# Joint high and low parts in a linear-attention and two-layer kernel: fewer, larger DMAs in another order

## The chip, the cores and the metric

One core of a Trainium2 chip runs the whole program. The metric is the device time of one execution in microseconds (us); the median of several executions is compared.

## The reference, cut to what matters

```python
# attention: batch 4, 8 heads, 768 positions, head dimension 48
for t in range(S):
    state = alpha[:, :, t, :, None] * state + einsum('bhd,bhe->bhde', k[:, :, t], v[:, :, t])
    y[:, :, t] = einsum('bhd,bhde->bhe', q[:, :, t], state)
x = y.transpose(0, 2, 1, 3).reshape(3072, 384)
h = x @ w_in                                  # 384 -> 2048, first layer
x = (h * tanh(softplus(h))) @ w_out           # 2048 -> 384
h = x @ w_in2                                 # second layer, other weights
out = (h * cos(h)) @ w_out2
```

## The kernel before, in words

**Layers.** Tokens are taken in six blocks of 512 (128 positions of each of four batches). A block passes through 16 pieces of the hidden dimension, so there are 96 tiles a layer and 192 steps and a few more. In step s TensorE computes the first product of tile s (L585: nine matmuls of 128x512) and the second product of tile s-3 (L608: nine more). Each product is made in three parts, since float32 numbers are split in a high part and a low part: high by high, weight-low by high, high by low. So x, g and the weights all exist as a `_hi` and a `_lo` array. ScalarE makes the activation (L720) and the high part of g (L713); GpSimd makes its low part (L1020). In steps 1 to 12 ScalarE and VectorE also split the weight pieces of the first layer (L658, L898), which SP loads with `load_w` (L317) into four raw buffers.

**Attention.** There are 24 chunks: 6 blocks by 4 batches, 128 positions each. Chunks 0 to 3 are computed at the start. Each later chunk c is "visited" by TensorE at the start of a step: steps 3, 7, 10 and 13 for chunks 4 to 7, then every fourth step (17, 21, 25, 29 for chunks 8 to 11, and so on). A visit consists of the state update `halves_update` (L493, from the turned keys `kd_t` and the values), `inner` (L536), the scores of the next chunk `scores` (L467, from its decayed keys and queries) and `from_states` (L552), and then the step's products follow. The y of block j's chunks has to be in x before the block starts: chunks 4 to 7 are x of steps 16 to 31, chunks 8 to 11 that of steps 32 to 47, and so on.

**The way of a chunk.** SP loads alpha (L295), q and k (L303) and v (L310) of chunk c+2 in the step that visits chunk c, each of the first two as two DMAs of 48 rows (heads of even and of odd number; the second half of the partitions starts at row 64). Two steps later VectorE scans alpha backwards (`shrink`, L810) and forwards (`grow`, L821); GpSimd multiplies the keys (L1027) and the queries (L1034) and decays the state (L1042). VectorE then turns the keys in 32x32 blocks (`turn_keys`, L836) one step later, SP sends the blocks to memory in four DMAs (`send_blocks`, L332) and, in the next step, fetches them back in four others, in pieces of 128 bytes, as `kd_t` (`load_keys`, L338).

**The way of y.** A visit leaves y in a PSUM pair. ScalarE copies it as `y_hi` (L681), VectorE takes the rest as `y_lo` (L892). y has 48 rows per head at partitions 0 and 64; x wants them dense, so `pack` moves each of `y_hi` and `y_lo` by six DMAs inside SBUF to `x_hi` and `x_lo` (L347 to L351).

**The order on SP.** All DMAs are issued by SP, in an order written out by hand; an instruction that waits holds up what is behind it. In one step:

```python
if turned_at(s - 1) is not None:
    load_keys(turned_at(s - 1))
c = values_at(s)
if c is not None:
    pack(c, y_hi, x_hi, xhi_ready, xhi_in)
...     # loads of chunk c + 2
...     # pack of y_lo, load_w, stores
if turned_at(s) is not None:
    send_blocks(turned_at(s))
```

TensorE's first product in step 16, 32, 48, 64 and 80 waits for the 24 DMAs of `x_hi` before the six high matmuls, and for those of `x_lo` before the last three. `load_w` of a piece waits until the piece four before has been split.

Of the kernel before, what the change touches and what calls it, by code (L numbers as in the profile page):

```python
# [120 lines left out]
def program(nc, aqk_in, v_in, w_in, mid, turned, out):  # L121
    with ExitStack() as ctx:
# [3 lines left out]
        def sem(name):  # L126
            return ctx.enter_context(nc.semaphore(name))
# [3 lines left out]
        w_raw = sb("w_raw", [P, RAWS, WCOLS])  # L131
        x_hi = sb("x_hi", [P, 2, KT, NT], F32R)
        x_lo = sb("x_lo", [P, 2, KT, NT], F32R)
        x_out = sb("x_out", [P, KT, NT])
# [20 lines left out]
        probs = sb("probs", [P, 2, PAIRS, P])  # L155
        kd_t = sb("kd_t", [P, 2, PAIRS, P])
        state = sb("state", [P, BATCH, PAIRS, D])
        mid_state = sb("mid_state", [P, PAIRS, D])
        y_hi = sb("y_hi", [P, PAIRS, P], F32R)
        y_lo = sb("y_lo", [P, PAIRS, P], F32R)  # L160
        ident = sb("ident", [P, P])
# [90 lines left out]
        inner_done = sem("inner_done")  # L252
        xhi_in = sem("xhi_in")
        xlo_in = sem("xlo_in")
        mid_ready = sem("mid_ready")
# [24 lines left out]

        by_token = turned.rearrange("(j r) i e -> r j i e", j=4)

# [3 lines left out]
        def _(sp):  # L286
            def load_a(c):
                if c >= 4:
                    sp.wait_ge(growth_ready, c - 3)
                for i in (1, 0):  # L290
                    if c == 0 and i == 0:
                        sp.wait_ge(a_pad, 1)
                    if 1 <= c < 4 and i == 0:
                        sp.wait_ge(a_pads, c)
                    sp.dma_start(a_of(c)[64 * i:64 * i + D, :], aqk_in[c, i, :, 0:AW]).then_inc(a_in_sem[c % 4], 16)  # L295

            def load_qk(c):
                if c >= BATCH:
                    sp.wait_ge(y_done, c - 3 if c < 6 else c - 1)
                for i in (1, 0):  # L300
                    if c < BATCH and i == 0:
                        sp.wait_ge(qk_pad, c + 1)
                    sp.dma_start(qk_of(c)[64 * i:64 * i + D, :],  # L303
                                 aqk_in[c, i, :, AW:AW + QK]).then_inc(qk_in_sem[qk_buffer(c)], 16)

# [14 lines left out]
            def load_pads():  # L320

                for i in range(2):
                    sp.dma_start(qk_own[i][P - 16:P, QK // 2:QK],
                                 aqk_in[0, 0, 0:16, AW:AW + QK // 2]).then_inc(pad_in, 16)

            def send_blocks(c):
                sp.wait_ge(blocks_ready, c - BATCH - 1)
                if c > BATCH + 2:
                    sp.wait_ge(kdt_in[(c - 1) % 2], kdt_loads(c - 1))
                for i in range(4):  # L330
                    rows = slice(32 * i, 32 * i + 32)
                    sp.dma_start(by_token[:, :, i, :], blocks_turned[rows, :, :]).then_inc(blocks_out, 16)  # L332

            def load_keys(c):
                sp.wait_ge(blocks_out, 64 * (c - BATCH - 1))
                sp.wait_ge(upd_done, c - 1)
                for i in range(4):
                    sp.dma_start(kd_t[:, c % 2, :, 32 * i:32 * i + 32],  # L338
                                 turned[:, i, :].rearrange("s (a d) -> s a d", a=PAIRS)).then_inc(kdt_in[c % 2], 16)

            def pack(c, y, x, ready, landed):

                j, b = c // BATCH, c % BATCH
                sp.wait_ge(ready, c + 1)
                to, y = x[:, j % 2, :, b * P:(b + 1) * P].bitcast(F32), y[:, :, :].bitcast(F32)
                for i in range(2):
                    sp.dma_start(to[D * i:D * i + D, :, :], y[64 * i:64 * i + D, 0:KT, :]).then_inc(landed, 16)  # L347
                sp.dma_start(to[96:128, 0, :], y[0:32, KT, :]).then_inc(landed, 16)
                sp.dma_start(to[96:112, 1, :], y[32:D, KT, :]).then_inc(landed, 16)
                sp.dma_start(to[112:128, 1, :], y[64:80, KT, :]).then_inc(landed, 16)  # L350
                sp.dma_start(to[96:128, 2, :], y[80:64 + D, KT, :]).then_inc(landed, 16)  # L351

# [9 lines left out]
            def step(s):  # L362
                if turned_at(s - 1) is not None:
                    load_keys(turned_at(s - 1))
                c = values_at(s)
                if c is not None:
                    pack(c, y_hi, x_hi, xhi_ready, xhi_in)
                if c is not None and c + 2 < CHUNKS:
                    load_a(c + 2)
                    load_qk(c + 2)  # L370
                    load_v(c + 2)
                if c is not None:
                    pack(c, y_lo, x_lo, xlo_ready, xlo_in)
# [51 lines left out]
        def _(pe):  # L425
# [131 lines left out]
            def first_product(s):  # L557
# [11 lines left out]
                if f == 0 and 0 < j < BLOCKS:  # L569
                    pe.wait_ge(xhi_in, 96 * BATCH * j)  # L570
                elif f == 0:
                    pe.wait_ge(xhi_ready, x_done(j))
# [5 lines left out]
                for wp, xp in ((w_hi, x_hi), (w_lo, x_hi), (w_hi, x_lo)):  # L578
                    if f == 0 and xp is x_lo:
                        if 0 < j < BLOCKS:  # L580
                            pe.wait_ge(xlo_in, 96 * BATCH * j)
                        else:
                            pe.wait_ge(xlo_ready, x_done(j))
                    for k in range(KT):
# [68 lines left out]
        def _(act):  # L653
# [148 lines left out]
        def _(dve):  # L802
            def shrink(c):
                dve.wait_ge(a_in_sem[c % 4], 32 * (c // 4 + 1))
                if c >= 2:
# [18 lines left out]
            def keys(c):  # L824
                dve.wait_ge(qk_in_sem[qk_buffer(c)], 32 * qk_loads(c))
                after = suffix[0:ROWS, c % 2, 1:AW + 1].rearrange("p (a t) -> p a t", a=PAIRS)
# [3 lines left out]
            def turn_keys(c):  # L830
# [3 lines left out]
                if c > BATCH + 2:  # L834
                    dve.wait_ge(blocks_out, 64 * (c - BATCH - 2))
                nc.vector.transpose(blocks_turned.rearrange("p j (a d) -> p a j d", a=PAIRS),  # L836
                                    k_of(c).rearrange("p a (j d) -> p a j d", j=4)).then_inc(blocks_ready, 1)

            def queries(c):
                dve.wait_ge(qk_in_sem[qk_buffer(c)], 32 * qk_loads(c))  # L840
                dve.wait_ge(growth_ready, c + 1)
# [43 lines left out]
            def keep_y_lo(c):  # L885
                dve.wait_ge(xhi_ready, c + 1)
                if c > BATCH:
                    dve.wait_ge(xlo_in, 96 * (c - BATCH))
                for here, rows, half in ((0, slice(0, ROWS), 0), (0, slice(64, ROWS), 1), (64, slice(0, D), 1)):
# [44 lines left out]
            def step(s):  # L934
# [9 lines left out]
                if c is not None:  # L944
# [64 lines left out]
        def _(pool):  # L1009
# [13 lines left out]
            def keys(c):  # L1023
                pool.wait_ge(qk_in_sem[qk_buffer(c)], 32 * qk_loads(c))
                pool.wait_ge(suffix_ready, c + 1)
# [4 lines left out]
            def queries(c):  # L1030
                pool.wait_ge(qk_in_sem[qk_buffer(c)], 32 * qk_loads(c))
                pool.wait_ge(growth_ready, c + 1)
# [41 lines left out]
            split_w(0)  # L1074
            split_w(2)
            prepare(4)
            for s in range(STEPS):
# [49 lines left out]
```

## Time and profile before

| | us |
|---|---|
| median of 3 runs | 893.93 (893.64 to 895.12) |
| the profiled execution | 895.97 |
| its span, first to last instruction | 894.2 |
| TensorE busy in it | 865.1 |
| VectorE, ScalarE, GpSimd busy | 435.2, 416.0, 339.1 |
| mean granted TensorE clock | 0.986 of full |

The span is what the trace covers; some 1.8 us of the execution lie around it. TensorE is busy for 97% of the span, so its idle stretches are few and can be read one by one. The first 210 us hold nearly all of them: attention's chunks 4 to 11 are computed there beside the first layer. From about 420 us on there is no attention left.

### The profile page before, as it was taken

What the parts mean: (1) busy time and instruction counts of PE and PEld (TensorE: products, weight loads), DVE (VectorE), ACT (ScalarE), POOL (GpSimd) and SP (SyncE); (2) the same over time, 40 slices, a digit from 0 to 9 for tenths busy, and PEclk for the clock granted to TensorE, in tenths of its full rate; (3) what the DMA queues carried; (4) which work ended last, traced back from release to release, by engine and by line L of the source; (5) the groups of instructions that cost most, each with busy time, mean ns of one, the idle gap of its engine ahead of it and who ended that gap; (6) DMA issues with size and microseconds to landing.
All of it is one profiled execution on the core that took longest, in us unless ns stands there. A gap on an engine that the chain in (4) does not pass through costs nothing.

```text
span 894.2 us, 16109 instructions
## 1 busy us (share of the span) xinstructions
PE 865.1 (97%) x6294; PEld 713.4 (80%) x6294; DVE 435.2 (49%) x689; ACT 416.0 (47%) x733; POOL 339.1 (38%) x271
## 2 busy tenths in 40 slices
PE   8898699999999999999999999999999999999998
PEld 7676578877888887888888788888888888888886
DVE  8783423233332443420023666566666565666664
ACT  3543223323333332333345755665655565656554
POOL 3342234444444455442355423232323232323233
PEclk9998799999999999999999999999999999999999
DMA  8645545444444534541043200200200200100000
GB/s 221 196 134 132 126 93 131 104 106 118 95 96 94 141 91 92 126 91 29 36 134 96 89 1 0 71 1 1 70 1 1 71 1 1 71 1 1 36 1 36
DMA packets 84812, 65.66 MB, mean 73 GB/s; under 512 B 45792, under 2 KB 70368, under 8 KB 84736
## 3 DMA queue, kind: packets, MB, share of 16 engines
q1 hardware_dynamic: 84736, 64.63, 27.6%
q8 instruction: 50, 0.82, 0.4%
q14 instruction: 26, 0.21, 0.1%
HBM read 42.57 MB, written 14.16 MB: 63 GB/s over the span
## 4 chain that ended last, share of the span: by engine, by line
PE 80%; SPq 8%; DMA 5%; DVE 4%; issue 2%; ACT 1%; POOL 1%; ACTq 0%; DVEq 0%; POOLq 0%
PE low L608 38%; PE low L585 27%; PE pair L585 10%; DMA turned<-probs 2%; DMA shared<-aqk_in 2%; SPq L347 1%; SPq L338 1%; SPq L332 1%; PE pair L552 1%; DVE growth L821 1%; PE pair L536 1%; PE low L493 1%; DVE suffix L810 1%; PE low L467 1%; SPq L295 1%
## 5 line engine op out<-in xcount | busy, mean ns | idle before, releaser
L1020 POOL TENSOR_TENSOR g_lo<-g,g_hi 128x512 fp32r<-128x512 f32 x192 | 255.5, 1331 | 474.6 <-ACT g_hi L713 474.6
L608 PE MATMUL low<-g_hi,w_hi 128*128 128x512 f32 x576 | 225.1, 391 | 0.3 <-DVE x_out L914 0.3
L608 PE MATMUL low<-g_hi,w_lo 128*128 128x512 f32 x576 | 224.8, 390 | 0.0
L713 ACT ACTIVATE g_hi<-g 128x512 fp32r<-128x512 f32 x192 | 120.6, 628 | 118.5 <-PE low L608 117.7
L608 PE MATMUL low<-g_lo,w_hi 128*128 128x512 f32 x576 | 166.3, 390 | 0.0
L608 PEld LDWEIGHTS low<-g_hi,w_hi 128*128 128x128 f32 x576 | 108.4, 188 | 24.1 <-DVE x_out L914 0.7
L608 PEld LDWEIGHTS low<-g_lo,w_hi 128*128 128x128 f32 x576 | 108.5, 188 | 22.8
L608 PEld LDWEIGHTS low<-g_hi,w_lo 128*128 128x128 f32 x576 | 108.4, 188 | 22.6
L585 PE MATMUL low<-x_hi,w_hi 128*128 128x512 f32 x432 | 126.2, 401 | 0.0
L585 PE MATMUL low<-x_lo,w_hi 128*128 128x512 f32 x432 | 122.6, 392 | 2.2 <-DMA x_lo<-y_lo 2.2
L585 PE MATMUL low<-x_hi,w_lo 128*128 128x512 f32 x432 | 122.5, 392 | 0.0
L720 ACT ACTIVATE g<-low 128x512 f32<-128x512 f32 x96 | 57.4, 598 | 123.8 <-PE low L585 123.8
L921 DVE TENSOR_SCALAR shared<-shared 128x512 f32<-128x512 f32 x96 | 42.3, 440 | 138.0 <-ACT shared L727 138.0
L585 PEld LDWEIGHTS low<-x_lo,w_hi 128*128 128x128 f32 x432 | 81.3, 189 | 20.4 <-DMA x_lo<-y_lo 3.4
L585 PEld LDWEIGHTS low<-x_hi,w_lo 128*128 128x128 f32 x432 | 82.1, 190 | 17.8
L585 PEld LDWEIGHTS low<-x_hi,w_hi 128*128 128x128 f32 x432 | 80.4, 190 | 17.7 <-issue 0.3
L810 DVE TENSOR_TENSOR_SCAN suffix<-shared,first_one 112x516 f32<-112x516 f32 x24 | 31.7, 1321 | 80.4 <-DMA shared<-aqk_in 80.3
L925 DVE SCALAR_TENSOR_TENSOR shared<-shared,top 128x512 f32<-128x512 f32 x96 | 65.9, 687 | 3.3
L727 ACT ACTIVATE shared<-low 128x512 f32<-128x512 f32 x48 | 28.7, 598 | 79.8 <-PE low L585 79.8
L727 ACT ACTIVATE shared<-pair 128x512 f32<-128x512 f32 x48 | 28.7, 598 | 74.3 <-PE pair L585 74.3
L740 ACT ACTIVATE shared<-shared 128x512 f32<-128x512 f32 x96 | 60.8, 633 | 3.0
L734 ACT ACTIVATE shared<-shared 128x512 f32<-128x512 f32 x96 | 59.9, 624 | 0.3 <-DVE shared L925 0.2
(110 smaller groups left out, 920.1 us busy)
## 6 DMA issues: line engine op xcount, KB each, us to landing
w_raw<-w_in SPq DMA_DIRECT2D x32, 384.0 KB, 3.5
shared<-aqk_in SPq DMA_DIRECT2D x44, 192.0 KB, 3.7
v_sb<-v_in SPq DMA_DIRECT2D x24, 256.0 KB, 4.0
shared<-aqk_in SPq DMA_DIRECT2D x48, 96.8 KB, 2.4
turned<-probs SPq DMA_DIRECT2D x72, 64.0 KB, 1.8
kd_t<-turned SPq DMA_DIRECT2D x72, 64.0 KB, 2.4
mid<-x_out SPq DMA_DIRECT2D x6, 768.0 KB, 3.5
shared<-mid SPq DMA_DIRECT2D x6, 768.0 KB, 5.6
```

The source lines that it names most:

```text
L295: sp.dma_start(a_of(c)[64 * i:64 * i + D, :], aqk_in[c, i, :, 0:AW]).then_inc(a_in_sem[c % 4], 16)
L585: mm = nc.tensor.matmul(bank, wp[:, f, k * P:(k + 1) * P], xp[:, j % 2, k, :], start=(n == 0), stop=(n == 3 * KT - 1))
L608: mm = nc.tensor.matmul(acc[m], wp[:, f, DM + m * P:DM + (m + 1) * P], gp[:, tile % GB, :], start=(f == 0 and n == 0), stop=(f == FT - 1 a ...
L713: nc.scalar.activation(g_hi[:, tile % GB, :], g[:, tile % GB, :], ACT.Copy).then_inc(ghi_ready, 1)
L720: nc.scalar.activation(g[:, tile % GB, :], h_of(tile), ACT.Mish).then_inc(g_ready, 1)
L727: nc.scalar.activation(u[:, tile % 2, :], h_of(tile), ACT.Identity, scale=1.0 / TWO_PI).then_inc(u_ready, 1)
L734: nc.scalar.activation(here, here, ACT.Abs).then_inc(abs_ready, 1)
L740: nc.scalar.activation(here, here, ACT.Sin, scale=-1.0, bias=TWO_PI / 4).then_inc(r_ready, 1)
L810: nc.vector.tensor_tensor_scan(after[:, 0:AW][:, ::-1], a_of(c)[0:ROWS, ::-1], first_one[0:ROWS, ::-1], 1.0, ALU.mult, ALU.add).then_inc(s ...
L921: nc.vector.tensor_scalar(un, un, ROUND, ROUND, ALU.add, ALU.subtract).then_inc(um_ready, 1)
L925: nc.vector.scalar_tensor_tensor(tn, un, -C2, part, ALU.mult, ALU.add).then_inc(w_ready, 1)
L1020: nc.gpsimd.tensor_tensor(g_lo[:, tile % GB, :], g[:, tile % GB, :], g_hi[:, tile % GB, :].bitcast(F32), ALU.subtract).then_inc(glo_ready, 1)
```

## The change

The high and the low part of x lie side by side in one array, and so do those of y, so six DMAs move both. Alpha, q and k come with 16 rows of padding between the halves, so a later chunk takes one DMA for alpha, one for q and k and one for v. The blocks of turned keys are sent in one DMA, with the pair index innermost, and come back in four, in pieces of 512 bytes. On SP the loads of chunk c+2 stand ahead of chunk c's y DMAs. Semaphores follow: one, `x_in`, stands for both parts. VectorE turns the keys ahead of the weight split of the same step, and GpSimd waits once, at the start, for the queries of chunk 4.

```diff
-        x_hi = sb("x_hi", [P, 2, KT, NT], F32R)
-        x_lo = sb("x_lo", [P, 2, KT, NT], F32R)
+        x_parts = sb("x_parts", [P, 2, KT, 2, NT], F32R)
+        x_hi, x_lo = x_parts[:, :, :, 0, :], x_parts[:, :, :, 1, :]
...
-        kd_t = sb("kd_t", [P, 2, PAIRS, P])
+        kd_rows = sb("kd_rows", [P, 2, PAIRS * P])
+        kd_t = kd_rows[:, :, :].rearrange("s i (d a) -> s i a d", a=PAIRS)
...
-        y_hi = sb("y_hi", [P, PAIRS, P], F32R)
-        y_lo = sb("y_lo", [P, PAIRS, P], F32R)
+        y_parts = sb("y_parts", [P, PAIRS, 2, P], F32R)
+        y_hi, y_lo = y_parts[:, :, 0, :], y_parts[:, :, 1, :]
...
-        by_token = turned.rearrange("(j r) i e -> r j i e", j=4)
+        by_token = turned.rearrange("(i r) j e -> j r i e", r=32)
...
             def load_a(c):
                 if c >= 4:
                     sp.wait_ge(growth_ready, c - 3)
+                if c >= BATCH:
+                    sp.dma_start(a_of(c)[0:ROWS, :], aqk_in[c, :, 0:AW]).then_inc(a_in_sem[c % 4], 16)
+                    return
...
             def load_qk(c):
                 if c >= BATCH:
                     sp.wait_ge(y_done, c - 3 if c < 6 else c - 1)
+                    sp.dma_start(qk_of(c)[0:ROWS, :], aqk_in[c, :, AW:AW + QK]).then_inc(qk_in_sem[qk_buffer(c)], 16)
+                    return
...
-                for i in range(4):
-                    rows = slice(32 * i, 32 * i + 32)
-                    sp.dma_start(by_token[:, :, i, :], blocks_turned[rows, :, :]).then_inc(blocks_out, 16)
+                sp.dma_start(turned, blocks_turned).then_inc(blocks_out, 16)
 
             def load_keys(c):
-                sp.wait_ge(blocks_out, 64 * (c - BATCH - 1))
+                sp.wait_ge(blocks_out, 16 * (c - BATCH - 1))
                 sp.wait_ge(upd_done, c - 1)
-                for i in range(4):
-                    sp.dma_start(kd_t[:, c % 2, :, 32 * i:32 * i + 32],
-                                 turned[:, i, :].rearrange("s (a d) -> s a d", a=PAIRS)).then_inc(kdt_in[c % 2], 16)
-
-            def pack(c, y, x, ready, landed):
+                for j in range(4):
+                    sp.dma_start(kd_rows[32 * j:32 * j + 32, c % 2, :].rearrange("r (i e) -> r i e", i=4),
+                                 by_token[j]).then_inc(kdt_in[c % 2], 16)
+
+            def pack(c):
 
                 j, b = c // BATCH, c % BATCH
-                sp.wait_ge(ready, c + 1)
-                to, y = x[:, j % 2, :, b * P:(b + 1) * P].bitcast(F32), y[:, :, :].bitcast(F32)
+                sp.wait_ge(xlo_ready, c + 1)
+                to, y = x_parts[:, j % 2, :, :, b * P:(b + 1) * P].bitcast(F32), y_parts[:, :, :, :].bitcast(F32)
                 for i in range(2):
-                    sp.dma_start(to[D * i:D * i + D, :, :], y[64 * i:64 * i + D, 0:KT, :]).then_inc(landed, 16)
-                sp.dma_start(to[96:128, 0, :], y[0:32, KT, :]).then_inc(landed, 16)
...
+                    sp.dma_start(to[D * i:D * i + D, :, :, :].rearrange("d k n t -> d (k n) t"),
+                                 y[64 * i:64 * i + D, 0:KT, :, :].rearrange("d k n t -> d (k n) t")).then_inc(x_in, 16)
+                sp.dma_start(to[96:128, 0, :, :], y[0:32, KT, :, :]).then_inc(x_in, 16)
...
                 c = values_at(s)
-                if c is not None:
-                    pack(c, y_hi, x_hi, xhi_ready, xhi_in)
                 if c is not None and c + 2 < CHUNKS:
                     load_a(c + 2)
                     load_qk(c + 2)
                     load_v(c + 2)
                 if c is not None:
-                    pack(c, y_lo, x_lo, xlo_ready, xlo_in)
+                    pack(c)
...
                 if f == 0 and 0 < j < BLOCKS:
-                    pe.wait_ge(xhi_in, 96 * BATCH * j)
+                    pe.wait_ge(x_in, 96 * BATCH * j)
...
             def keep_y_hi(c):
                 act.wait_ge(y_done, c + 1)
                 if c > BATCH:
-                    act.wait_ge(xhi_in, 96 * (c - BATCH))
-                    act.wait_ge(xlo_ready, c)
+                    act.wait_ge(x_in, 96 * (c - BATCH))
...
-                nc.vector.transpose(blocks_turned.rearrange("p j (a d) -> p a j d", a=PAIRS),
+                nc.vector.transpose(blocks_turned.rearrange("p j (d a) -> p a j d", a=PAIRS),
                                     k_of(c).rearrange("p a (j d) -> p a j d", j=4)).then_inc(blocks_ready, 1)
...
                     keep_y_lo(c)
+                if turned_at(s) is not None:
+                    turn_keys(turned_at(s))
                 piece = split_at(s)
                 if piece is not None and lo_owner(piece) == 1:
                     split_w(piece)
...
-                if turned_at(s) is not None:
-                    turn_keys(turned_at(s))
...
             split_w(0)
             split_w(2)
+            pool.wait_ge(qd_ready, BATCH + 1)
             prepare(4)
```

## Rows read from the trace of the kernel before

**Rows 1.** The page, busy us, share of the span, instructions.

```profile
PE 865.1 (97%) x6294; PEld 713.4 (80%) x6294; DVE 435.2 (49%) x689; ACT 416.0 (47%) x733; POOL 339.1 (38%) x271
```

**Rows 2.** Waits of TensorE: line, releaser, us in total, times, longest.

```profile
PE low L493 <- DMA kd_t<-turned: 9.5, 2, 7.8
```

**Rows 3.** TensorE's instructions in time: start, us, line, shapes, idle before.

```profile
75.57 0.25 PE L493 MATMUL low<-v_sb,kd_t 64*64 64x48 f32 x2
...
80.79 0.34 PE L467 MATMUL low<-shared 48*64 48x64 f32 x1 [4.09 <-issue]
...
88.82 0.84 PE L585 MATMUL low<-x_hi,w_hi 128*128 128x512 f32 x3
...
96.53 0.61 PE L608 MATMUL low<-g_lo,w_hi 128*128 128x512 f32 x2
104.94 0.34 PE L493 MATMUL low<-v_sb,kd_t 64*64 64x48 f32 x2 [7.79 <-DMA kd_t<-turned]
...
113.74 0.84 PE L585 MATMUL low<-x_hi,w_hi 128*128 128x512 f32 x3
...
127.88 0.25 PE L493 MATMUL low<-v_sb,kd_t 64*64 64x48 f32 x2 [1.74 <-DMA kd_t<-turned]
...
197.92 0.84 PE L585 MATMUL low<-x_hi,w_hi 128*128 128x512 f32 x3
...
201.61 0.97 PE L585 MATMUL low<-x_lo,w_hi 128*128 128x512 f32 x3 [2.16 <-DMA x_lo<-y_lo]
```

**Rows 4.** Stretches: us, PE, PEld, DVE, ACT, POOL busy, clock, DMA, GB/s.

```profile
82.00:88.00 6.00, 6.00 (x46) 4.76 (x39) 2.38 (x6) 2.20 (x5) 0.39 (x1) 0.60 0.49 169
...
202.00:208.00 6.00, 6.00 (x140) 4.65 (x138) 0.52 (x2) 1.23 (x2) 2.57 (x3) 0.72 0.39 75
```

**Rows 5.** SP's DMA issues in time: start, us, line, arrays, count.

```profile
84.03 1.32 SPq L347 DMA_DIRECT2D x_hi<-y_hi  x2
...
87.94 1.04 SPq L295 DMA_DIRECT2D shared<-aqk_in  x2
...
95.00 1.85 SPq L332 DMA_DIRECT2D turned<-probs  x4
101.00 2.12 SPq L338 DMA_DIRECT2D kd_t<-turned  x4
...
196.50 1.31 SPq L347 DMA_DIRECT2D x_lo<-y_lo  x2
```

**Rows 6.** VectorE's and GpSimd's instructions in time: start, us, idle before.

```profile
77.36 1.23 DVE L821 TENSOR_TENSOR_SCAN growth<-shared,first_inv 112x516 f32<-112x516 f32 x1
...
84.04 1.29 DVE L892 TENSOR_TENSOR y_lo<-pair,y_hi 112x256 fp32r<-112x256 f32 x3 [0.77 <-ACT y_hi L681]
88.31 0.96 DVE L898 TENSOR_TENSOR w_lo<-w_raw,w_hi 128x768 fp32r<-128x768 f32 x1 [2.97 <-ACT w_hi L658]
...
98.86 2.15 DVE L821 TENSOR_TENSOR_SCAN growth<-shared,first_inv 112x516 f32<-112x516 f32 x1
...
186.85 1.29 DVE L892 TENSOR_TENSOR y_lo<-pair,y_hi 112x256 fp32r<-112x256 f32 x3 [0.56 <-ACT y_hi L681]
...
78.38 1.19 POOL L1027 TENSOR_TENSOR shared<-shared,suffix 112x512 f32<-112x512 f32 x1 [4.71 <-DMA shared<-aqk_in]
79.52 1.17 POOL L1034 TENSOR_TENSOR shared<-shared,growth 112x512 f32<-112x512 f32 x1
```

**Rows 7.** The page, DMA issues: count, KB each, median us to landing.

```profile
shared<-aqk_in SPq DMA_DIRECT2D x44, 192.0 KB, 3.7
...
x_lo<-y_lo SPq DMA_DIRECT2D x40, 72.0 KB, 3.4
out<-x_out SPq DMA_DIRECT2D x3, 256.0 KB, 2.4
```

**Rows 8.** VectorE's growth scan of chunk 4, as in rows 6.

```profile
31.44 2.79 DVE L821 TENSOR_TENSOR_SCAN growth<-shared,first_inv 112x516 f32<-112x516 f32 x1
```

**Rows 9.** TensorE in chunk 9's state update: stretch, us, busy, clock, DMA.

```profile
146.40:146.83 0.43, 0.43 (x30) 1.00 0.56 229
```

More of the change, by code:

```diff
@@ L252, in program @@
         inner_done = sem("inner_done")
-        xhi_in = sem("xhi_in")
-        xlo_in = sem("xlo_in")
+        x_in = sem("x_in")
         mid_ready = sem("mid_ready")
@@ L294, in load_a @@
                         sp.wait_ge(a_pads, c)
-                    sp.dma_start(a_of(c)[64 * i:64 * i + D, :], aqk_in[c, i, :, 0:AW]).then_inc(a_in_sem[c % 4], 16)
+                    rows = slice(64 * i, 64 * i + D)
+                    sp.dma_start(a_of(c)[rows, :], aqk_in[c, rows, 0:AW]).then_inc(a_in_sem[c % 4], 16)
             def load_qk(c):
@@ L299, in load_qk @@
                     sp.wait_ge(y_done, c - 3 if c < 6 else c - 1)
+                    sp.dma_start(qk_of(c)[0:ROWS, :], aqk_in[c, :, AW:AW + QK]).then_inc(qk_in_sem[qk_buffer(c)], 16)
+                    return
                 for i in (1, 0):
-                    if c < BATCH and i == 0:
+                    if i == 0:
                         sp.wait_ge(qk_pad, c + 1)
-                    sp.dma_start(qk_of(c)[64 * i:64 * i + D, :],
-                                 aqk_in[c, i, :, AW:AW + QK]).then_inc(qk_in_sem[qk_buffer(c)], 16)
+                    rows = slice(64 * i, 64 * i + D)
+                    sp.dma_start(qk_of(c)[rows, :], aqk_in[c, rows, AW:AW + QK]).then_inc(qk_in_sem[c], 16)
             def load_v(c):
@@ L323, in load_pads @@
                     sp.dma_start(qk_own[i][P - 16:P, QK // 2:QK],
-                                 aqk_in[0, 0, 0:16, AW:AW + QK // 2]).then_inc(pad_in, 16)
+                                 aqk_in[0, 0:16, AW:AW + QK // 2]).then_inc(pad_in, 16)
             def send_blocks(c):
@@ L348, in pack @@
-                sp.dma_start(to[96:128, 0, :], y[0:32, KT, :]).then_inc(landed, 16)
-                sp.dma_start(to[96:112, 1, :], y[32:D, KT, :]).then_inc(landed, 16)
-                sp.dma_start(to[112:128, 1, :], y[64:80, KT, :]).then_inc(landed, 16)
-                sp.dma_start(to[96:128, 2, :], y[80:64 + D, KT, :]).then_inc(landed, 16)
+                    sp.dma_start(to[D * i:D * i + D, :, :, :].rearrange("d k n t -> d (k n) t"),
+                                 y[64 * i:64 * i + D, 0:KT, :, :].rearrange("d k n t -> d (k n) t")).then_inc(x_in, 16)
@@ L353, in load_x2 @@
+                sp.dma_start(to[96:128, 0, :, :], y[0:32, KT, :, :]).then_inc(x_in, 16)
+                sp.dma_start(to[96:112, 1, :, :], y[32:D, KT, :, :]).then_inc(x_in, 16)
+                sp.dma_start(to[112:128, 1, :, :], y[64:80, KT, :, :]).then_inc(x_in, 16)
+                sp.dma_start(to[96:128, 2, :, :], y[80:64 + D, KT, :, :]).then_inc(x_in, 16)
             def load_x2(j):
@@ L578, in first_product @@
                 for wp, xp in ((w_hi, x_hi), (w_lo, x_hi), (w_hi, x_lo)):
[L579 to L583, printed above, removed]
+                    if f == 0 and xp is x_lo and not 0 < j < BLOCKS:
+                        pe.wait_ge(xlo_ready, x_done(j))
                     for k in range(KT):
@@ L803, in shrink @@
             def shrink(c):
-                dve.wait_ge(a_in_sem[c % 4], 32 * (c // 4 + 1))
+                dve.wait_ge(a_in_sem[c % 4], 32 + 16 * (c // 4))
                 if c >= 2:
@@ L824, in keys @@
             def keys(c):
-                dve.wait_ge(qk_in_sem[qk_buffer(c)], 32 * qk_loads(c))
+                dve.wait_ge(qk_in_sem[qk_buffer(c)], 16 + 16 * qk_loads(c))
                 after = suffix[0:ROWS, c % 2, 1:AW + 1].rearrange("p (a t) -> p a t", a=PAIRS)
@@ L834, in turn_keys @@
                 if c > BATCH + 2:
-                    dve.wait_ge(blocks_out, 64 * (c - BATCH - 2))
-                nc.vector.transpose(blocks_turned.rearrange("p j (a d) -> p a j d", a=PAIRS),
+                    dve.wait_ge(blocks_out, 16 * (c - BATCH - 2))
+                nc.vector.transpose(blocks_turned.rearrange("p j (d a) -> p a j d", a=PAIRS),
                                     k_of(c).rearrange("p a (j d) -> p a j d", j=4)).then_inc(blocks_ready, 1)
             def queries(c):
-                dve.wait_ge(qk_in_sem[qk_buffer(c)], 32 * qk_loads(c))
+                dve.wait_ge(qk_in_sem[qk_buffer(c)], 16 + 16 * qk_loads(c))
                 dve.wait_ge(growth_ready, c + 1)
@@ L886, in keep_y_lo @@
                 dve.wait_ge(xhi_ready, c + 1)
-                if c > BATCH:
-                    dve.wait_ge(xlo_in, 96 * (c - BATCH))
                 for here, rows, half in ((0, slice(0, ROWS), 0), (0, slice(64, ROWS), 1), (64, slice(0, D), 1)):
@@ L1023, in keys @@
             def keys(c):
-                pool.wait_ge(qk_in_sem[qk_buffer(c)], 32 * qk_loads(c))
+                pool.wait_ge(qk_in_sem[qk_buffer(c)], 16 + 16 * qk_loads(c))
                 pool.wait_ge(suffix_ready, c + 1)
@@ L1030, in queries @@
             def queries(c):
-                pool.wait_ge(qk_in_sem[qk_buffer(c)], 32 * qk_loads(c))
+                pool.wait_ge(qk_in_sem[qk_buffer(c)], 16 + 16 * qk_loads(c))
                 pool.wait_ge(growth_ready, c + 1)
@@ L1090, in with_gap, with in_rows @@
         return np.concatenate([np.zeros((CHUNKS, 2, D, PAIRS, 1), np.float32), x], axis=4)
-    def flat(x):
-        return x.reshape(CHUNKS, 2, D, -1)
+    def in_rows(x, pad):
+        x = x.reshape(CHUNKS, 2, D, -1)
+        return np.concatenate([x[:, 0], np.full((CHUNKS, 64 - D, x.shape[3]), pad, np.float32), x[:, 1]], axis=1)
     def values_of(x):
@@ L1112 @@
         "aqk_in": np.ascontiguousarray(np.concatenate(
-            [flat(with_gap(by_chunk(alpha))), flat(by_chunk(q)), flat(by_chunk(k))], axis=3)),
+            [in_rows(with_gap(by_chunk(alpha)), 1.0), in_rows(by_chunk(q), 0.0), in_rows(by_chunk(k), 0.0)], axis=2)),
         "v_in": values_of(v),
```

## The prediction, made before the changed kernel ran

> **What bounds the kernel now.** I read the page first: TensorE is busy for 865.1 of 894.2 us [rows 1]. [...] Next I read the waits by engine, for TensorE: the largest is the turned keys [rows 2]. Then I listed TensorE's instructions in order of time. It stands still four times for long in the part that the change touches [rows 3]: 4.09 us before the scores of chunk 7 (step 10), 7.79 us before the update of chunk 7 (step 13), 1.74 us before that of chunk 8 (step 17), 2.16 us in step 32 for the low part of x. In steady stretches between them TensorE never waits. After a long stop the granted clock falls to half for a while: 0.60 of full over 82 to 88 us and 0.72 over 202 to 208 us [rows 4]. That is a second price of a stop.
>
> So the question is which wait ends last at each of the four stops, and what comes next once it is gone.
>
> **Chunk 7's turned keys (step 13), the largest stop.** SP's queue sets it [rows 5]. The y DMAs of chunk 6 start at 84.03, take 3.9 us for six issues, then come the loads of chunk 8 (87.94), six more y DMAs, a weight load, and only at 95.00 the four DMAs that send the turned blocks. They have landed at 101.00, when the four key loads are issued, and the keys are there at 104.94. The changed queue: the loads come first; six y DMAs, not twelve, start when y_lo is there, at 84.04 + 1.29 = 85.3 [rows 6], and end at 89.2 if each costs what it costs now. The weight load waits for the low split at 88.31 + 0.96 = 89.3 [rows 6], then one send is issued at about 89.8. One DMA of 256 KB out of SBUF takes 2.4 us now when alone [rows 7]; with a weight load and y DMAs ahead of it I allow up to the 6.0 us that the four needed (95.00 to 101.00). So it lands between 92.2 and 95.8, and the keys 3.9 us later (101.00 to 104.94 now), at 96.1 to 99.7. TensorE arrives at 96.53 + 0.61 = 97.14 [rows 3].
>
> What is late next? The same visit also needs the scores of chunk 8, whose queries GpSimd multiplies after VectorE's growth scan. That scan ends at 98.86 + 2.15 = 101.0 [rows 6] and the queries take 1.17 us, so they are ready at 102.3 with or without the change: this chain starts from ScalarE's and VectorE's splits of a weight piece in step 12, which follow TensorE's own steps. Step 10 already shows a visit bound by this chain: it lasts from 75.57 to 88.82, 13.25 us with its first step, while step 13 lasts from 97.14 to 113.74, 16.60 us [rows 3]. I take step 13 to become like step 10: **-3.35 us**. The bounds: -2.2 if the half clock lasts as long as it does now, -6.5 if it does not fall at all.
>
> **Step 10 itself: nothing.** Its queue story looks the same: keys 7 were multiplied at 78.38, after 4.71 us of waiting for the load [rows 6], and the change brings that load some 5 us earlier, since the six y DMAs ahead of it (3.9 us) go behind it and four sends become one. But the growth scan of chunk 7 starts at 77.36 only, and the keys at about 77.2 then run beside it. A scan with GpSimd at work beside it took 2.15 us, one alone 1.23 [rows 6]. Scan to 79.5, queries to 80.7: the 80.69 of now. The stop and its half clock stay: **0 us** (bounds -0.9, if keys and scan don't disturb each other, and +0.3).
>
> **Chunk 8's keys (step 17): -1.74 us.** The chain before it is late by the same queue. With step 13's visit 3.35 us earlier, its send goes out with one issue about 7 us after the values and its keys land about 5 us before they are wanted. Bounds: -1.74 and -1.0.
>
> **Step 32: -3.84 us.** The low y DMAs of chunk 11 were issued from 196.50 [rows 5], after loads that were themselves behind the key loads, and TensorE stopped for 2.16 us; the 6 us at clock 0.72 [rows 4] cost 0.28 x 6 = 1.68 more. Changed: y_lo is there at 186.85 + 1.29 = 188.1, six issues to 192.0, landing 3.4 us behind (the worst median of a y DMA now [rows 7]): 195.4. The new wait asks for both halves before the high products, so its deadline is 197.92, not 199.4 [rows 3]: 2.5 us of slack. The same slack holds at the other four block starts, which have no stop now. Bounds: -3.84 and 0.
>
> **The start: -0.5 us.** GpSimd now waits for the queries of chunk 4 before it decays the state and takes g_lo. Those stand behind it; nobody wants them for the next steps. In return the growth scan of chunk 4 need not take 2.79 us [rows 8] but 1.23 as alone. The queries come 2.4 us sooner, yet the mask of chunk 4 also sits behind a weight split that waits for ScalarE, so I keep 0.5. Bounds: 0 and -2.5 (stop gone and a half clock after it too).
>
> **What costs nothing.** Loads with 16 rows of padding are 17% larger; a load of 192 KB lands in 3.7 us [rows 7] and they now start earlier by more than that. Turning the keys ahead of a weight split in VectorE's queue moves 0.7 us of work by one place; the weight load on SP stands ahead of the send anyway. Keeping y_hi now waits for both halves of the chunk before, which landed about 5 us earlier.
>
> **The one unknown price** is the layout of the turned keys. Pairs now lie innermost, so TensorE loads kd_t with a step of 16 bytes between columns, and VectorE writes the transpose so. No row of before reads or writes so. The nearest is the update's stretch with dense keys: 0.43 us per visit at full clock [rows 9], 20 visits. No cost: 0. If its weight loads take twice the time and it is they that set the pace: 20 x 0.43 = +8.6 us. [...]
> [...]
>
> **Sum.** 3.35 + 1.74 + 3.84 + 0.5 = 9.43 us. The profiled execution took 895.97 us, so 886.5; it is 2.0 us above the median of the runs, 893.93, so against that **884.5 us**. About 0.2% (1.8 us) is what a measurement can tell from no change.
>
> **Rivals.**
> 1. *Strided keys cost.* The stretch doubles, as above: 884.5 + 8.6 = 893.1. [...] Against: the updates' matmuls run side by side on parts of the array, and a column need not be the pace. At a third more it is 887.4; at three times, 901.7. Chance 0.25 (range 889 to 898).
> 2. *Slower: y late at the block starts.* If a merged y DMA with twice the pieces costs twice the issue, 1.3 us and not 0.65, y of a block's last chunk is issued 3.9 us later and lands at 199.3 against 197.92: 1.4 us, plus about 1.7 of half clock, at each of five block starts: +15.5. Step 32's old stop is replaced by it, so 893.9 - 3.35 - 1.74 - 0.5 - 3.84 + 15.5 = 900.0. It decides from 2.5 us of extra issue and landing together. Against: the issues with 144 pieces (84.03, two of them) are hardly dearer than those with 32 of the same six. Chance 0.07.
> 3. *Keys of chunk 7 still late.* If the send and key loads crawl behind the weight load, beyond 101.3, step 13 wins less than 2: 887 to 890. Chance 0.08.
> 4. *Step 10's stop goes too*, because I have its last wait wrong: 4.09 + about 3 of half clock more: 877.4. Chance 0.05.
> My forecast, 881 to 888: 0.55.
>
> **How the numbers follow.** Below 881 lie 0.04; above 893.5 lie rival 2 and nearly half of rival 1, with other mishaps about 0.16. So 881 to 893.5 leaves out 0.2. Faster: 0.55 + 0.08 + 0.05 and about 0.05 of rival 1 = 0.73. Same 0.12, slower 0.15.
>
> **What the profile after would show.** Right: TensorE's wait for kd_t under 2.5 us in total and the visit of step 13 led by a stop of about 4 us before L467's scores; still a stop of about 4 us in step 10; no stop in steps 17 and 32; SP free before each visit; the update's stretch 0.4 us. Wrong: a stretch of 0.8 us or more (rival 1), stops at steps 16, 32, 48, 64, 80 for DMAs of y (rival 2), y issues well over 0.65 us, or no stop at step 10 (rival 4).

## The result and the profile after

The changed kernel takes 892.9 us (median of 12 runs, 891.59 to 893.46); the kernel before, run beside it, 894.51 us (12 runs). The ratio is 0.9978, interval 0.9968 to 0.9987: 0.22% faster, some 2 us, where 9.4 us (1.05%) was forecast. 892.9 lies inside the stated range, near its upper end, but the forecast change was more than four times the measured one.

The page of the changed kernel, and TensorE's waits there (line, releaser, total us, times, longest):

```profile
PE 873.0 (98%) x6294; PEld 724.1 (81%) x6294; DVE 439.5 (49%) x689; ACT 418.9 (47%) x733; POOL 333.6 (37%) x271
...
PE low L470 <- issue: 7.8, 3, 3.7
PE low L496 <- DVE probs L859: 2.9, 1, 2.9
```

Against [rows 1] and [rows 2], two kinds of stop are gone as foreseen: TensorE waits neither for the turned keys nor for x. Its idle time is 10.7 us less (span minus busy time, 29.1 and now 18.4 us), but it is *busy* 7.9 us longer, with the same 6294 matmuls. That is the first thing to see: most of the gain went not into a new wait but into the work itself.

TensorE's instructions in order of time, changed kernel (start, us, line, shapes, idle before), the ones that answer to [rows 3]:

```profile
75.97 0.32 PE L496 MATMUL low<-v_sb,kd_rows 64*64 64x48 f32 x2
81.33 0.33 PE L470 MATMUL low<-shared 48*64 48x64 f32 x1 [3.75 <-issue]
89.32 0.84 PE L585 MATMUL low<-x_parts,w_hi 128*128 128x512 f32 x3
97.62 0.32 PE L496 MATMUL low<-v_sb,kd_rows 64*64 64x48 f32 x2
102.93 0.33 PE L470 MATMUL low<-shared 48*64 48x64 f32 x1 [3.70 <-issue]
110.39 0.84 PE L585 MATMUL low<-x_parts,w_hi 128*128 128x512 f32 x3
122.72 0.32 PE L496 MATMUL low<-v_sb,kd_rows 64*64 64x48 f32 x2
...
194.57 0.84 PE L585 MATMUL low<-x_parts,w_hi 128*128 128x512 f32 x3
```

Step 13 now runs from 97.62 to 110.39, 12.77 us, and looks like step 10 (75.97 to 89.32): a stop of 3.7 us before the scores, none before the update. Before it took 16.60 [rows 3], so it won 3.8. Step 17's stop is gone, and step 32 starts at 194.57 and runs through. Chunk 8's update starts 5.16 us earlier than before (122.72 against 127.88).

What set step 13 is read from VectorE and GpSimd (split of a weight, backward scan, growth scan, then GpSimd's keys and queries):

```profile
97.00 0.96 DVE L895 TENSOR_TENSOR w_lo<-w_raw,w_hi 128x768 fp32r<-128x768 f32 x1 [3.12 <-ACT w_hi L658]
97.88 1.22 DVE L809 TENSOR_TENSOR_SCAN suffix<-shared,first_one 112x516 f32<-112x516 f32 x1
...
99.35 2.16 DVE L820 TENSOR_TENSOR_SCAN growth<-shared,first_inv 112x516 f32<-112x516 f32 x1
...
99.25 1.18 POOL L1024 TENSOR_TENSOR shared<-shared,suffix 112x512 f32<-112x512 f32 x1 [3.59 <-DVE suffix L809]
101.65 1.18 POOL L1031 TENSOR_TENSOR shared<-shared,growth 112x512 f32<-112x512 f32 x1 [1.23 <-DVE growth L820]
```

The queries end at 102.83, TensorE goes on at 102.93. And SP's queue in step 10, which answers to [rows 5]:

```profile
85.91 1.27 SPq L351 DMA_DIRECT2D x_parts<-y_parts  x2
...
90.49 0.38 SPq L336 DMA_DIRECT2D turned<-probs  x1
94.25 1.76 SPq L342 DMA_DIRECT2D kd_rows<-turned  x4
```

The send is issued at 90.49 (95.00 before), the key loads at 94.25 (101.00 before). The two y DMAs of 288 pieces each cost 1.27 us of issue together, two of 144 pieces 1.31 to 1.32 [rows 5]: twice the data at the same price.

Now the loss. Chunk 9's update, one stretch at full clock (us, busy of each engine, clock, DMA share, GB/s), against [rows 9], and the weight loads of the updates by their form (busy us, mean ns of one), of the changed kernel:

```profile
141.70:142.48 0.78, 0.78 (x30) 0.76 (x30) 0.00 (x0) 0.59 (x1) 0.00 (x0) 1.00 0.00 0
...
L496 PEld LDWEIGHTS low<-v_sb,kd_rows 64*64 64x64 f32 x160 | 20.6, 210 | 9.8 <-issue 9.4 <-DMA kd_rows<-turned 0.4
L496 PEld LDWEIGHTS low<-v_sb,kd_rows 64*48 64x48 f32 x160 | 15.8, 180 | 0.0
...
L835 DVE STREAM_TRANSPOSE probs<-shared 128x512 f32<-128x512 f32 x18 | 19.8, 1098 | 67.0 <-POOL shared L1024 67.0
```

The same weight loads and the transpose of the kernel before:

```profile
L493 PEld LDWEIGHTS low<-v_sb,kd_t 64*64 64x64 f32 x160 | 11.2, 139 | 18.5 <-DMA kd_t<-turned 10.4 <-issue 8.2
L493 PEld LDWEIGHTS low<-v_sb,kd_t 64*48 64x48 f32 x160 | 9.0, 124 | 0.0
L836 DVE STREAM_TRANSPOSE probs<-shared 128x512 f32<-128x512 f32 x18 | 12.8, 709 | 18.9 <-POOL shared L1027 14.5 <-DMA turned<-probs 4.3
```

And the first update matmuls of chunk 9's visit with the step's first product behind it, before and then changed:

```profile
146.43 0.25 PE L493 MATMUL low<-v_sb,kd_t 64*64 64x48 f32 x2
...
148.40 0.98 PE L585 MATMUL low<-x_hi,w_hi 128*128 128x512 f32 x3
```

```profile
141.72 0.32 PE L496 MATMUL low<-v_sb,kd_rows 64*64 64x48 f32 x2
...
144.18 0.96 PE L585 MATMUL low<-x_parts,w_hi 128*128 128x512 f32 x3
```

Sixteen more columns cost 15 ns before (124 to 139) and 30 ns now (180 to 210): each column takes twice the time, 1.9 ns and not 0.94. The update's stretch grew from 0.43 to 0.78 us, by 0.35, and a whole visit without stops from 1.97 to 2.46 us, by 0.49. The other 0.14 us lies right behind the stretch, in `inner`, beside whose first matmuls (from 142.48) the last weight loads of the update still run (from 142.54 and 142.55): its scores start 0.62 us after `inner` and not 0.48. Sixteen visits, chunks 8 to 23, carry this in full: 16 x 0.49 = 7.8 us.

### The profile page after: what moved, and what is told of

Read it like the earlier page. It is cut to its first block, busy times and chain, and to the rows that moved or that the text cites. A ratio compares the mean times of both kernels' runs of the same rounds, so it can differ in the third digit from the quotient of the medians.

```text
span 891.4 us, 15876 instructions
## 1 busy us (share of the span) xinstructions
PE 873.0 (98%) x6294; PEld 724.1 (81%) x6294; DVE 439.5 (49%) x689; ACT 418.9 (47%) x733; POOL 333.6 (37%) x271
## 4 chain that ended last, share of the span: by engine, by line
PE 94%; DVE 2%; issue 2%; ACT 1%; POOL 0%; DMA 0%; ACTq 0%; DVEq 0%; POOLq 0%
PE low L608 43%; PE low L585 33%; PE pair L585 11%; PE low L496 2%; PE pair L555 1%; PE pair L539 1%; PE low L470 1%; DVE suffix L809 1%; DVE w_lo L895 1%; DVE growth L820 0%; DMA shared<-aqk_in 0%; PE low L523 0%; PE top L515 0%; PE low L515 0%; PE top L470 0%
## 5 line engine op out<-in xcount | busy, mean ns | idle before, releaser
L1017 POOL TENSOR_TENSOR g_lo<-g,g_hi 128x512 fp32r<-128x512 f32 x192 | 252.9, 1317 | 494.0 <-ACT g_hi L712 493.8
L585 PE MATMUL low<-x_parts,w_hi 128*128 128x512 f32 x864 | 247.1, 395 | 0.0
L585 PEld LDWEIGHTS low<-x_parts,w_hi 128*128 128x128 f32 x864 | 162.1, 190 | 34.6
L585 PE MATMUL low<-x_parts,w_lo 128*128 128x512 f32 x432 | 122.8, 393 | 0.0
L585 PEld LDWEIGHTS low<-x_parts,w_lo 128*128 128x128 f32 x432 | 81.9, 190 | 17.5
L585 PE MATMUL pair<-x_parts,w_hi 128*128 128x512 f32 x288 | 80.8, 389 | 0.0
L585 PEld LDWEIGHTS pair<-x_parts,w_hi 128*128 128x128 f32 x288 | 54.1, 188 | 11.2
L835 DVE STREAM_TRANSPOSE probs<-shared 128x512 f32<-128x512 f32 x18 | 19.8, 1098 | 67.0 <-POOL shared L1024 67.0
```

What stands on the lines that cost most here:

```text
L585: mm = nc.tensor.matmul(bank, wp[:, f, k * P:(k + 1) * P], xp[:, j % 2, k, :], start=(n == 0), stop=(n == 3 * KT - 1))
L835: nc.vector.transpose(blocks_turned.rearrange("p j (d a) -> p a j d", a=PAIRS), k_of(c).rearrange("p a (j d) -> p a j d", j=4)).then_inc(b ...
L1017: nc.gpsimd.tensor_tensor(g_lo[:, tile % GB, :], g[:, tile % GB, :], g_hi[:, tile % GB, :].bitcast(F32), ALU.subtract).then_inc(glo_ready, 1)
```

## The experiments

Theory S: the 16-byte step between the columns of the turned keys ate the gain, and all else went about as forecast. Rivals: the merged arrays or DMAs disturb TensorE; or the start, or SP, lost it.

**1. Three steps of the columns, all else equal.** The changed kernel with the old route of the keys (four sends, four loads), and the pairs interleaved by one, two or four:

```diff
+INNER = 1            # 2, 4 in the other two
-        kd_t = kd_rows[:, :, :].rearrange("s i (d a) -> s i a d", a=PAIRS)
+        kd_parts = kd_rows[:, :, :].rearrange("s i (b m a) -> s i b a m", a=INNER, m=P)
...
-                sp.dma_start(turned, blocks_turned).then_inc(blocks_out, 16)
+                for i in range(4):
+                    rows = slice(32 * i, 32 * i + 32)
+                    sp.dma_start(by_token[:, :, i, :], blocks_turned[rows, :, :]).then_inc(blocks_out, 16)
```

> The changed kernel, but the turned keys lie densely again (a step of 4 bytes between the columns that TensorE loads), which takes the old route to memory and back: four sends, four loads in pieces of 128 bytes. Theory S (the 16-byte step is what ate the gain): the update's stretch falls from 0.76 to 0.40 us and a visit from 2.46 to 1.97 us, 20 times, so about 9 to 10 us less than the changed kernel: 883 to 885 us. Rival R (the visits are longer because the shared arrays or the larger DMAs disturb TensorE's reads): the stretch stays near 0.76 us and the time near 893 us. Rival Q (the old route's six more microseconds on SP bring stops back at step 13 or 32): stretch 0.40 us but stops for kd or x, 886 to 890 us.

> As keys_step4, but two pairs interleaved: a step of 8 bytes between columns, pieces of 256 bytes on the way back; the transpose is written as two instructions. [...] Rival P (the price grows with the step, in proportion): stretch about 0.52 us, some 3 us slower than keys_step4.

> As keys_step4, but all four pairs interleaved, as in the change (16 bytes between columns), still with four sends and four loads on the old order of memory. Theory S: stretch 0.76 us, visit 2.46 us, the transpose 1.10 us and not 0.71, time within 1 us of the changed kernel, about 893. Rival R: the same as keys_step4.

| step between columns | us (median) | ratio to before, interval |
|---|---|---|
| 4 bytes | 884.33 | 0.9877 (0.9860 to 0.9894) |
| 8 bytes | 884.75 | 0.9882 (0.9863 to 0.9900) |
| 16 bytes | 892.38 | 0.9968 (0.9955 to 0.9982) |

The weight loads of 64 columns in the three, and the transposes (in the second kernel two of half the size), in that order:

```profile
L503 PEld LDWEIGHTS low<-v_sb,kd_rows 64*64 64x64 f32 x160 | 11.1, 138 | 10.9 <-issue 6.3 <-DMA kd_rows<-turned 3.4 <-ACT kd_rows L671 1.2
L842 DVE STREAM_TRANSPOSE probs<-shared 128x512 f32<-128x512 f32 x18 | 12.8, 710 | 54.4 <-POOL shared L1031 54.4
```

```profile
L503 PEld LDWEIGHTS low<-v_sb,kd_rows 64*64 64x64 f32 x160 | 11.5, 139 | 10.3 <-issue 6.3 <-DMA kd_rows<-turned 2.8 <-ACT kd_rows L671 1.2
L843 DVE STREAM_TRANSPOSE probs<-shared 128x256 f32<-128x256 f32 x36 | 13.9, 424 | 57.5 <-POOL shared L1033 57.4
```

```profile
L503 PEld LDWEIGHTS low<-v_sb,kd_rows 64*64 64x64 f32 x160 | 20.6, 210 | 12.0 <-issue 9.4 <-DMA kd_rows<-turned 2.6
...
L842 DVE STREAM_TRANSPOSE probs<-shared 128x512 f32<-128x512 f32 x18 | 19.7, 1096 | 61.8 <-POOL shared L1031 61.8
```

A step of 8 bytes is free within the noise, one of 16 costs 8.05 us. So S holds, and the price sets in between the two. It does not grow in proportion to the step (rival P); a step beyond 16 bytes was not run. The shared arrays and the y DMAs cost TensorE nothing (rival R): all three have them, and with dense keys a visit takes 1.97 us, as before. With two four-byte columns in 16 bytes the loads keep their pace (139 ns against 138 for 64 columns), with one in 16 bytes they take 210 ns, and each column twice the time.

Two things come with these kernels. With dense keys and the old route, a stop for the keys of chunk 7 is back in step 13 (2.9 us, rival Q in part), and the stop before the scores there is 0.4 us and not 3.7. And the kernel with 16 bytes and the old route (892.38 us) is no slower than the changed kernel (892.9): the route for which the layout was made, one send, bought nothing that can be measured.

**2. The layout alone, put into the kernel before.**

```diff
-        kd_t = sb("kd_t", [P, 2, PAIRS, P])
+        kd_rows = sb("kd_rows", [P, 2, PAIRS * P])
+        kd_t = kd_rows[:, :, :].rearrange("s i (d a) -> s i a d", a=PAIRS)
```

> The kernel before with one part of the change alone: pairs innermost in the turned keys (16 bytes between the columns that TensorE loads; the way back goes in pieces of 512 bytes, still four sends and four loads). Theory S: each visit from chunk 8 on is 0.49 us longer, 16 times, and the visits before it by a few tenths: 8 to 9 us slower than before, ratio 1.009 to 1.010. Rival T (the larger pieces bring the keys sooner and pay part of it back at steps 13 and 17): 5 to 7 us slower.

Measured: 897.15 us against 894.18, 3.0 us by the medians, and by the ratio 1.0019 (1.0002 to 1.0036) 1.7 us. Both expectations missed: the price is far smaller here. Its visits are as long as in the changed kernel, 2.45 us from chunk 9 on, and its last visit starts 3.2 us later than before's (415.10 against 411.88), not the 7.4 that the fifteen visits ahead of it would add. The trace says where the rest went. Step 32, with TensorE's products there:

```profile
199.18 0.84 PE L608 MATMUL low<-g_lo,w_hi 128*128 128x512 f32 x3
199.86 0.84 PE L585 MATMUL low<-x_hi,w_hi 128*128 128x512 f32 x3
200.54 0.84 PE L585 MATMUL low<-x_hi,w_lo 128*128 128x512 f32 x3
201.50 0.96 PE L585 MATMUL low<-x_lo,w_hi 128*128 128x512 f32 x3
```

Of the stop of 2.16 us some 0.3 is left (the products start every 0.68 us, the low ones 0.96 behind the last), and the clock does not fall (1.00 over 202 to 208 us, 0.72 before). The low part of x is there at 201.50, about when it was before (201.61); TensorE wants it 1.9 us later, so most of the 3.8 us of step 32 are not paid. How much of this the slower visits do alone is not shown: in this execution the send of chunk 12's keys, ahead of the y DMAs in SP's queue, also went faster (3.1 us from its issue to the key loads, 5.0 before). Chunk 8's update starts 1.4 us earlier (126.45), but that is lost again, as its visit falls in part in a stretch of half clock (0.58 of full over 128 to 129 us, 0.50 over 129 to 131) and takes 3.1 us, and chunk 9's starts 0.6 us late. Where SP's queue was late, the slower TensorE waited less for it; the two prices did not simply add.

**3. GpSimd's wait at the start.** Removed from the changed kernel, then from the kernel with dense keys:

```diff
-            pool.wait_ge(qd_ready, BATCH + 1)
```

> The changed kernel without GpSimd's wait for the queries of chunk 4. Theory W (this wait only moves GpSimd's work from beside the growth scan to beside the weight splits, which the mask of chunk 4 stands behind): chunk 4's visit starts about 0.5 to 1 us earlier than 39.31 and the time falls by as much, 892 us. Rival: the later start comes from the strided keys of chunks 0 to 4 alone; then removing the wait costs up to 1 us or changes nothing.

> keys_step4 (dense keys, old route of the keys) also without GpSimd's wait. Theory: the two prices are separate and add: 8.05 for the step of 16 bytes and 3.3 for the wait, so 884.3 - 3.3 = 881.0 us; chunk 4's visit starts near 37 us with no fall of the clock behind it. Rival: the wait costs only beside strided keys (start of chunks 0 to 3 slower); then 884 us again.

With strided keys: 889.63 us, ratio 0.9942 (0.9924 to 0.9961), 3.3 us faster than the changed kernel by the medians; chunk 4's visit starts at 37.65, not 39.31, and the clock does not fall behind it (1.00 over 38 to 44 us, against 0.72). That is theory W's direction, but more than its 0.5 to 1 us. With dense keys: 884.34 us, the same as with the wait (884.33): the expected sum of the two missed. VectorE in the changed kernel and then in the one without the wait shows what the wait trades:

```profile
31.96 1.22 DVE L820 TENSOR_TENSOR_SCAN growth<-shared,first_inv 112x516 f32<-112x516 f32 x1
...
33.90 4.60 DVE L895 TENSOR_TENSOR w_lo<-w_raw,w_hi 128x768 fp32r<-128x768 f32 x2
38.42 0.41 DVE L859 TENSOR_TENSOR probs<-low,causal_half 128x256 f32<-128x256 f32 x1
```

```profile
31.92 1.54 DVE L820 TENSOR_TENSOR_SCAN growth<-shared,first_inv 112x516 f32<-112x516 f32 x1
...
35.03 1.81 DVE L895 TENSOR_TENSOR w_lo<-w_raw,w_hi 128x768 fp32r<-128x768 f32 x2
36.76 0.41 DVE L859 TENSOR_TENSOR probs<-low,causal_half 128x256 f32<-128x256 f32 x1
```

and GpSimd's low parts of g beside those splits, with the wait and without:

```profile
35.19 2.49 POOL L1017 TENSOR_TENSOR g_lo<-g,g_hi 128x512 fp32r<-128x512 f32 x2
```

```profile
35.26 2.72 POOL L1017 TENSOR_TENSOR g_lo<-g,g_hi 128x512 fp32r<-128x512 f32 x1 [0.70 <-ACT g_hi L712]
```

The scan is short with the wait, as the prediction said (1.22 us against 2.79 before [rows 8]; without the wait it takes 1.54 here). But GpSimd's work then runs beside the next two weight splits, which take 4.60 us as a pair and not 1.81, and the mask stands behind them. Where the two engines met, one gave way: here the splits, in the other kernel GpSimd, whose single g_lo takes 2.72 us where two took 2.49. With dense keys this part lies 0.6 to 0.9 us earlier, and the collision falls on another instruction: without the wait the growth scan takes 2.79 us and the visit starts at 38.25; with it the visit starts at 35.76 but then stops for 3.2 us, for a state sum behind another slow split. What this place costs hung on tenths of a microsecond.

**4. What won steps 13 and 32: fewer issues, or the order?** Both on the kernel with dense keys and no GpSimd wait (884.34 us). First twelve y DMAs again:

```diff
+                for n in range(2):
+                    for i in range(2):
+                        sp.dma_start(to[D * i:D * i + D, :, n, :], y[64 * i:64 * i + D, 0:KT, n, :]).then_inc(x_in, 16)
...
```

> dense_nowait, but the high and low y go by six DMAs each again (twelve, one after the other, all behind the loads and behind y_lo). Theory M (it is the number of issues on SP that set steps 13 and 32): the last six are issued 3.9 us later; step 13's keys come about 3.9 us later, so its stop grows by 1 to 3 us; at the block starts the slack of 2.5 us is overdrawn by about 1.4 us, at five places, each with up to 1.7 us of half clock: 5 to 16 us slower than dense_nowait. Rival O (the order of loads and y DMAs did it all): within 1 us of dense_nowait.

Then the y DMAs ahead of the loads:

```diff
+                if c is not None:
+                    pack(c)
                 if c is not None and c + 2 < CHUNKS:
                     load_a(c + 2)
...
-                if c is not None:
-                    pack(c)
```

> dense_nowait, but the six y DMAs stand ahead of the loads of chunk c+2 again. Theory M: the loads come 4 to 6 us later; they were several microseconds early, so little is lost: step 10's keys are multiplied about when the growth scan ends anyway: within 1 us of dense_nowait. Rival O: step 10's and 13's stops grow by 3 us or more, 3 to 8 us slower.

Apart: 887.98 us, 3.6 slower, between the 5 to 16 of theory M and the 1 of rival O. The largest stop is in step 13, 4.5 us and not 2.7:

```profile
102.25 0.34 PE L503 MATMUL low<-v_sb,kd_rows 64*64 64x48 f32 x2 [4.49 <-DMA kd_rows<-turned]
```

In the profiled execution chunk 8's update starts 1.3 us later than without the change (123.75 against 122.48), 0.5 of it by a stop for the keys in step 17. Of the block starts only step 80 stops, for 0.3 us, though 1.4 us of lateness were expected at each: in step 31 the last y DMA is issued at 191.14, and step 32 starts at 193.75 without a wait, so a landing of 3.4 us, as the sum took it, was too long. Y first: 887.28 us, 2.9 slower, and theory M had said within 1 (rival O 3 to 8). Step 10's stop grew from 4.2 to 5.7 us, and step 13's wait for keys from 2.7 to 4.7:

```profile
81.93 0.34 PE L477 MATMUL low<-shared 48*64 48x64 f32 x1 [5.66 <-issue]
```

So the load of chunk 7 was not early by "several microseconds"; put behind six issues it is late again. By the medians merging and order are worth about the same, some 3 us each. A part of both differences is not explained: chunk 19's visit takes 1.97 us in the profiled execution with neither edit, 2.75 with the y DMAs apart and 3.30 with y first.

**5. What holds steps 10 and 13 now.** In VectorE's step the two scans go ahead of the weight split:

```diff
+                c = prepared_at(s)
+                if c is not None:
+                    shrink(c)
...
+                    grow(c)
...
                 piece = split_at(s)
                 if piece is not None and lo_owner(piece) == 1:
                     split_w(piece)
-                c = prepared_at(s)
...
```

> dense_nowait, but in VectorE's step the two scans of the next chunk stand ahead of the split of a weight piece. Theory G (steps 10 and 13 are bound by split, scans, keys and queries in a row, not by DMAs): step 10's stop falls from about 4 us to 1 us or less and its half clock goes too; step 13's stop is then set by the turned keys, 2 to 3 us; in all 6 to 11 us faster, 870 to 875 us. Rival D (the stops come from the loads or the keys' way after all): less than 2 us faster.

Then also SP's loads ahead of the key loads of the same step:

> prepare_first, but on SP the three loads of chunk c+2 stand ahead of the key loads of chunk c+1 as well. Theory G (in prepare_first step 10 waits for the load of chunk 7, issued at 71.0 behind the wait for the sent blocks): the load is issued about 4 us sooner, step 10's stop of 2.7 us and most of the half clock behind it go: 3 to 6 us faster than prepare_first, 873 to 876 us. Rival K (the key loads, now behind, come too late for their visits): stops for kd at steps 10 or 13, 877 to 880 us.

The first: 878.51 us, ratio 0.9824 (0.9800 to 0.9848), 5.8 us faster than without, just under theory G's 6. Step 13 has no half clock left (1.00 over 96 to 102 us), and its stop for the keys is 1.3 us. Step 10 still stops, for more than the 1 us expected, and its half clock stays (0.54 over 79 to 85 us):

```profile
78.40 0.34 PE L477 MATMUL low<-shared 48*64 48x64 f32 x1 [2.73 <-issue]
...
74.37 2.80 POOL L1031 TENSOR_TENSOR shared<-shared,suffix 112x512 f32<-112x512 f32 x1 [1.73 <-DMA shared<-aqk_in]
```

GpSimd waited for the load until 74.37, and beside VectorE's scan and split its keys took 2.80 us and not 1.18. The second: 877.70 us, ratio 0.9803 (0.9778 to 0.9829). Step 10's stop is 1.4 us and its half clock gone (1.00 over 76 to 82 us), but the keys of chunk 7 are 3.1 us late (rival K), so chunk 8's update starts only 1.9 us earlier than in the first, and 0.8 us of that goes in chunk 19's visit. The two intervals overlap. By the median it is the fastest version run: some 14.5 us faster than the changed kernel, whose ratio of 0.9978 makes 892.2 beside the same kernel before (894.18).

## Why the prediction went wrong

- **The step that failed: "the one unknown price", the layout of the turned keys, taken at 0.** No run shows the term 0 for a step of 16 bytes, and none of before reads at such a step: it was the author's assumption. The runs showed 8.05 us in its place (experiment 1), which is rival 1, at 8.6 us and chance 0.25. The trace of before held rows that spoke against 0: 64 columns took 139 ns and 48 took 124, so a weight load's time does go by its columns, 0.94 ns each, and the stretch of about 0.4 us for 32 loads is what 56 columns on average at that pace make, if four loads go side by side (an estimate: 32/4 x 56 x 0.94 = 421 ns). That suggests that the weight loads set the pace there, so that a doubled column would show. The same sum with 1.9 ns gives 0.85 us, and 0.76 to 0.78 was measured, so the estimate leans a little high. That "a column need not be the pace" was argued, not read. Rival 1 had the doubled stretch, but the closeness of its 8.6 to 8.05 is partly luck: it took 20 visits at 0.43 us, where the stretch grew by 0.35, `inner` by 0.14, and 16 visits carried both in full.
- **Step 13, -3.35: right**, measured 3.8 (16.60 to 12.77 us), with the stop before the scores in place of the one before the keys. The keys were expected between 96.1 and 99.7; they were there when TensorE came to them, at 97.62.
- **Step 10, 0: right in mechanism.** The load is earlier, the scan beside the keys takes 2.16 us, the stop stays at 3.75 and so does the half clock (0.56 over 82 to 88 us, 0.60 before). Experiment 5 shows the chain to be the bound: with the scans ahead of the split the stop falls from 4.2 to 2.7 us, and there the load is what comes last.
- **Step 17, -1.74: right**, the stop is gone.
- **Step 32, -3.84: the stop and the fall of the clock are gone.** The merged DMAs are not its only cure: experiment 2 loses all but 0.3 us of the same stop without them, and in experiment 4 it is gone both with twelve y DMAs behind the loads and with six ahead of them.
- **The start, -0.5: wrong in sign.** Chunk 4's visit starts 0.9 us later (39.31 against 38.39). The scan did shorten, the splits behind it grew by more (experiment 3). What is "late next" after the scan was named (the mask behind a split), but not that GpSimd's work would fall on those splits.
- **Rival 2, late y at the block starts,** did not happen, and its premise, a dearer issue for a DMA with twice the pieces, is refuted here: 1.27 us for two against 1.32.

With the keys dense, on their old route, the rest of the change gives 884.33 us against the forecast 884.5, by the ratio 1.23% (1.06 to 1.40%), where the sum had 1.05%. That close a meeting is partly luck. In that kernel chunk 5's visit starts 1.1 us later than before (60.97 against 59.84), where the sum had 0.5 earlier, and the way from chunk 6's update to chunk 8's is 7.0 us shorter (45.33 against 52.31), where the sum had 5.1; step 32 won 3.9. Another 1.1 us was won where the sum has no term, 0.7 of it between the updates of chunks 19 and 20: "in steady stretches between them TensorE never waits" passed over a stop of 0.9 us there (at 339.08 before).

## What to carry to other kernels

A new layout can have a price on every engine that reads or writes it, not only on the DMA that it is made for: here TensorE's loads of 64 columns took 210 ns and not 139, VectorE's transpose 1.10 us and not 0.71. Look at the distance between neighbours along the fastest axis; where 16 bytes part two four-byte elements, try 8, which cost nothing here (884.75 us against 884.33 with 4). Whether a load's pace matters can be estimated from the trace: compare the same instruction at two sizes, and see if the count times that slope fills the stretch. A stop that goes away can uncover the next chain: here the 7.8 us for the keys of step 13 gave way to 3.7 us before its scores. And what one engine no longer does beside one instruction it can do beside the next: the scan went from 2.79 to 1.22 us, the pair of splits behind it from 1.81 to 4.60.

## What the hardware showed that was not expected

- TensorE's weight loads of the turned keys (float32): 0.94 ns per column at a step of 4 or 8 bytes (124 ns for 48 columns, 139 for 64), 1.9 ns at 16 bytes (180 and 210 ns). VectorE's transpose of 128x512, writing at a step of 16 bytes, took 1.10 us and not 0.71; written at 8 bytes in two halves it took 0.42 us each.
- SP's issue time for a y DMA inside SBUF hardly changed between 144 and 288 pieces (1.32 and 1.27 us for the two); the landing went from 2.3 and 3.4 us (medians of the high and the low part, 72 KB) to 3.0 us (144 KB).
- At the start, where VectorE's weight splits and GpSimd's g_lo ran beside each other, one of them gave way, and not always the same: the splits (4.60 us for two, GpSimd's two g_lo 2.49), or GpSimd (2.72 us for one g_lo, the splits 1.81 for two). Which instruction paid shifted with tenths of a microsecond.
- After a stop of 3.7 us with a short update before it, as after one of 4.1, the clock stood at half for some 5 to 6 us (0.56 of full granted over 82 to 88 us, 0.61 over 103 to 109 us in the changed kernel); with stops of 1.3 and 2.7 us in the same two places (scans first) only the longer was followed by one.
